# The triangular inverse of a chunked recurrence by two 32x32 blocks in compact form, powers turned by VectorE, first batch in another order

## The diff under test

The inverse is made from the two diagonal 32x32 blocks and the block below them. Rounds r1 to r4 work on matrices that hold the two diagonal blocks only (T^32 = 0 there), with the power (64 columns) and the compact sum (32 columns) in one product of 96 columns for each head; the transpose of the power is made by VectorE, block by block, out of PSUM. GpSimd then adds the identity, and ScalarE (for r1 VectorE) copies the power and the sum; it waits for VectorE's part of the group to be done. r5 (32 columns), r6 (32) and r7 (64) finish the diagonal blocks and the lower block. The same code serves all batches: the groups T42 and T31 and the turned form are gone, and the first batch uses `LAST_PERIOD`, whose order is new. Mask constants are in a tile and a load of their own.

```diff
+HC = C // 2
+TM = C + HC
 ...
-LAST_PERIOD = ("A3", "A1", "A2", "T42", "B2", "B3", "scan", "den", "C3", "B1", "inv", "A4", "C1", "B5", "C2", "bk", "C4")
-FIRST_PERIOD = ("B3", "A3", "scan", "B4", "den", "A1", "B1", "C2", "T42", "inv", "B2", "A2", "bk", "C4", "C3", "C1", "A4", "T31", "B5")
+LAST_PERIOD = ("A1", "A2", "A3", "scan", "B3", "den", "B1", "B2", "C3", "C1", "inv", "C2", "bk", "A4", "C4", "B5")
 ...
     for i in range(-3, N + 3):
-        for what in FIRST_PERIOD if i < NC else LAST_PERIOD if i <= LAST_ALONE else PERIOD:
+        for what in LAST_PERIOD if i <= LAST_ALONE else PERIOD:
 ... GpSimd
+            def make_qi(j, n):
+                taken(pool, f"r{j}", n)
+                nc.gpsimd.tensor_tensor(gt(QI[j][:]), gt(QT[j][:]),
+                                        (eye if j == 1 else twice).unsqueeze(1).to_broadcast([P, 4, C]), ALU.add
                                         ).then_inc(qi_made[j], 1)
+            def make_nd(n):
+                taken(pool, "r5", n)
+                nc.gpsimd.tensor_tensor(ND[:].rearrange("p (x b t) -> p x b t", x=4, b=2),
+                                        N5[:]... to_broadcast([P, 4, 2, HC]),
+                                        blocks... to_broadcast([P, 4, 2, HC]), ALU.mult).then_inc(nd_made, 1)
 ... ScalarE
+            def after_vector(group, i, *whats):
+                ops = {"r1": 2, "r2": 1, "r3": 1, "r4": 1, "r5": 1, "r6": 1}
                 is_full(act, group, i)
+                partly_out(act, sum(ops[x] for x in whats if x in members_of(group, i)), group, i)
+                return PB[PLACE[group, i][0]]
+            def sums(tile, group, i, ps):
+                freed(nc.scalar.copy(by_bank(tile[:]), ps[:, :, 0:2 * TM]), group, i)
+            def put_back(i, ps):
+                freed(nc.scalar.copy(M5[:, 0:C], ps[:, 0, 2 * TM:2 * TM + C]), "B1", i)
                 for p in range(2):
+                    freed(nc.scalar.copy(M5[half(1 - p), C:2 * C], ps[half(p), 1, 2 * TM:2 * TM + C]), "B1", i)
 ... VectorE
-            def first(group, i, tile):
-                is_full(dve, group, i)
-                lo, hi = columns(group, i) if all(flips_of(group, i)) else (0, 8 * C)
-                freed(nc.vector.tensor_copy(tile[:, lo:hi], PB[PLACE[group, i][0]][:, 0, lo:hi]), group, i)
+            def flipped(j, group, i, ps):
+                freed(nc.vector.transpose(ug(QT[j]), pair(ps, 0, TM)[:, :, :, 0:C]), group, i)
 ... in lower(), one more:
+                freed(nc.vector.tensor_tensor(
+                    ug(at(QO, n))[:, :, :, 0:HC], pair(ps, 0, C)[:, :, :, 0:HC],
+                    below.unsqueeze(1).unsqueeze(1).to_broadcast([P, 2, 2, HC]), ALU.mult), "C2", i)
 ... A2, VectorE
+                    flipped(1, "A2", n, ps)
+                    freed(nc.vector.tensor_tensor(ug(TM_[1]), pair(ps, 0, TM),
+                                                  less_one.unsqueeze(1).unsqueeze(1).to_broadcast([P, 2, 2, TM]), ALU.add),
                           "A2", n)
 ... TensorE
-            def square(j, out, to, R, lo, both_=True):        # 16 products of 64 columns (8 for r5)
-            def extend(j, out, to, M, lo):                    # 8 products of 64 columns
-            def double(out, Q, R, lo):                        # 8 products of 128 columns (first batch)
-            def turn_back(out, bank_, R, lo):                 # 2 transposes of 128x128 (first batch)
+            def rounds(out, to, w, left, right):
+                for g, p, u in HEADS:
+                    col = to + g * w
+                    mm = nc.tensor.matmul(out[half(p ^ u), u, col:col + w], left(g, p, u), right(g, p, u), start=True,
+                                          stop=True)
                 return mm
+            def doubled(j, n, out):
+                taken(pe, f"r{j - 1}", n)
+                pe.wait_ge(qi_made[j - 1], n + 1)
+                return rounds(out, 0, TM, by_head(QI[j - 1], C), by_head(TM_[j - 1], TM))
             def round5(n, out):
                 taken(pe, "r4", n)
+                pe.wait_ge(qi_made[4], n + 1)
+                return rounds(out, 2 * TM, HC, by_head(QI[4], C), by_head(M4, HC))
             def round6(n, out):
                 taken(pe, "r5", n)
+                return rounds(out, 2 * TM, HC, by_head(at(QO, n), C), by_head(M5, HC))
             def round7(n, out):
                 taken(pe, "r6", n)
+                pe.wait_ge(nd_made, n + 1)
+                return rounds(out, 2 * TM, C, by_head(ND, C), by_head(EW, C))
```

More of the change, by code:

```diff
@@ L60, in table @@
 def table(i):
-    return FIRST if i < NC else LAST if i <= LAST_ALONE else BESIDE
+    return LAST if i <= LAST_ALONE else BESIDE
 def chunk_of(what, i):
[L67 to L73, removed]
+    first = what in ("o2", "o3") and i <= NC + 2
+    n = i - 2 if first else i + LEAD[what]
     return n if 0 <= n < (NC if first else N) else None
 def period_of(what, n):
-    if n < NC and what in ("r1", "o2", "o3"):
-        return n - 1 if what == "r1" else n + 2
-    return n - LEAD[what]
+    return n + 2 if n < NC and what in ("o2", "o3") else n - LEAD[what]
 def members_of(group, i):
@@ L120, in drains_of @@
         i, = args
[L121 to L127, removed]
+        ops = {"r1": 3, "r2": 2, "r3": 2, "r4": 2, "r5": 4, "r6": 1, "r7": 1, "U": 1, "o2": 1, "X": 1, "o3": 1, "s2": 1,
+               "s1": 3, "s3": 3, "ST": 1, "o1": 2}
         return sum(ops[x] for x in members_of(what, i))
@@ L306, in program @@
         ident = consts[:, 0:P]
-        eye, low, upp = (consts[:, P + j * C:P + (j + 1) * C] for j in range(3))
-        starts = consts[:, P + 3 * C:P + 7 * C]
+        eye, starts = consts[:, P:P + C], consts[:, P + C:P + 5 * C]
+        masks = sb("masks", [P, MASK_ENDS[-1]])
+        low_blocks, upps, less_one, twice, blocks, below, corner, _, _ = (
+            masks[:, lo:hi] for lo, hi in zip(MASK_ENDS, MASK_ENDS[1:]))
+        upp = upps[:, 2 * C:3 * C]
         warm = sb("warm", [P, 1])
@@ L411, in sent, with ug, pair @@
                     eng.wait_ge(written[j], 16 * NT * b // OB_DEPTH)
[L413 to L431, removed]
+        def ug(tile):
+            return tile[:].rearrange("p (u g t) -> p u g t", u=2, g=2)
+        def pair(ps, lo, w):
+            return ps[:, :, lo:lo + 2 * w].rearrange("p u (g t) -> p u g t", g=2)
         def gt(ap):
@@ L490, in _ @@
             load_ea(1)
+            sp.dma_start(masks[:], t["masks"]).then_inc(masks_in, 16)
             load_vt(0)
@@ L594, in make_den @@
                                         last_w(n).unsqueeze(2), ALU.mult).then_inc(ended, 1)
[L596 to L616, removed]
             for what, i, *args in ORDER:
@@ L620, in _ @@
                     make_bk(i + LEAD["bk"])
[L621 to L638, removed]
@@ L639, in _ @@
                 elif what == "den":
                     make_den(i + LEAD["den"])
[L641 to L653 removed]
+                elif what == "A2":
+                    make_qi(1, chunk_of("r1", i))
+                elif what == "B1":
+                    if chunk_of("r2", i) is not None:
+                        make_qi(2, chunk_of("r2", i))
+                    if chunk_of("r5", i) is not None:
+                        make_nd(chunk_of("r5", i))
+                elif what == "C1":
+                    if chunk_of("r3", i) is not None:
+                        make_qi(3, chunk_of("r3", i))
+                elif what == "A1":
+                    if chunk_of("r4", i) is not None:
+                        make_qi(4, chunk_of("r4", i))
@@ L689, in _ @@
                 if what == "A1":
-                    second("A1", n, R47)
-                elif what == "B1":
-                    second("B1", n, R25)
-                elif what == "C1":
-                    second("C1", n, R36)
-                elif what in ("T42", "T31"):
-                    is_full(act, what, n)
-                    for x in members_of(what, n):
-                        turned_back((what, n), int(x[1]), turned_in(x, PB[PLACE[what, n][0]]))
-                elif what == "A2" and turned(chunk_of("r1", n)):
-                    is_full(act, "A2", n)
-                    src = PB[PLACE["A2", n][0]][:, 1, 0:2 * C].rearrange("p (g t) -> p g t", g=2)
-                    for p in range(2):
-                        freed(nc.scalar.copy(with_sums(R1, 0)[half(p), 1, 0], src[half(1 - p)]), "A2", n)
-                    freed(nc.scalar.copy(at(VK, chunk_of("r1", n))[:, 2 * D:4 * D],
-                                         PB[PLACE["A2", n][0]][:, 1, 4 * C:4 * C + 2 * D]), "A2", n)
-                elif what == "A2":
-                    is_full(act, "A2", n)
-                    ps = PB[PLACE["A2", n][0]]
-                    freed(nc.scalar.copy(R1[:].rearrange("p (u c) -> p u c", u=2), ps[:, :, 0:4 * C]), "A2", n)
-                    freed(nc.scalar.copy(by_bank(at(VK, n)[:]), ps[:, :, 4 * C:4 * C + 2 * D]), "A2", n)
@@ new lines, in _ @@
```

(94 more changed lines are left out.)

177 lines of the change are left out of this document (39 added, 138 removed), and 2 rows, old and new, of the table LEAD.

## The computation

```python
def _attn_ref(r, k, v, w, a, b):              # B, H, S, D = 4, 8, 768, 40, float32
    state = np.zeros((B, H, D, D))
    for t in range(S):
        y[:, :, t] = np.einsum('bhd,bhde->bhe', rt, state)
        Sa = np.einsum('bhde,bhe->bhd', state, at)
        state_decay = state * wt[:, :, None, :] - np.einsum('bhd,bhe->bhde', Sa, bt)
        state = state_decay + np.einsum('bhd,bhe->bhde', vt, kt)
    return y

def _moe_ref(x, U, V, w_ch1, w_ch2):          # x (4, 768, 320), w_ch1 (320, 1280)
    u = x + (x.transpose(0, 2, 1) @ U @ V).transpose(0, 2, 1)
    return u + np.maximum(u @ w_ch1, 0.0) @ w_ch2

def _moe2_ref(x, w_gate, wq, wk, wv, wo):     # 4 experts of causal attention, head size 64
    # the two largest of x @ w_gate, softmax of the two, then for each expert e
    # softmax(scale * q @ k.T, causal) @ v @ wo[e], weighed and summed

def reference(...):                           # the three, one behind the other
    return _moe2_ref(_moe_ref(_attn_ref(r, k, v, w, a, b)))
```

## Baseline

| what | value |
|---|---|
| median of 3 runs | 1102.58 us (1099.3 to 1107.42) |
| profiled execution | 1102.97 us, span 1101.2 us |
| granted TensorE clock, mean | 0.977 |
| PE busy | 1005.2 us (91%), 23136 instructions |
| DVE busy | 580.9 us (53%) |
| ACT busy | 435.7 us (40%) |
| POOL busy | 323.8 us (29%) |

### One profiled run, no edit

How to read it: one execution, slowest core, us unless ns; L and a number is a source line. 1 busy time by engine, 2 the same in 40 slices (tenths; PEclk the granted TensorE clock), 3 DMA queues, 4 the chain that set the end, 5 groups by cost and what they waited for, 6 DMA issues and landing times. The chain is left out here.

```text
span 1101.2 us, 51473 instructions
## 1 busy us (share of the span) xinstructions
PE 1005.2 (91%) x23136; PEld 729.8 (66%) x23136; DVE 580.9 (53%) x1288; ACT 435.7 (40%) x1219; POOL 323.8 (29%) x564
## 2 busy tenths in 40 slices
PE   4888877999999998999999898999999898999987
PEld 3666665667666786666766687666666787555566
DVE  6877862444346887234345787333335775210274
ACT  3766753322223565322223555422123554310165
POOL 4555553333333533123332444122322420000000
PEclk9999998999999999999999999899999998999989
DMA  7233332134122322112211231111110111000000
GB/s 241 73 109 94 110 102 80 39 94 126 48 68 61 94 62 73 32 45 65 67 42 50 86 99 54 58 41 48 41 48 24 50 57 41 21 1 1 1 13 25
DMA packets 47994, 68.38 MB, mean 62 GB/s; under 512 B 19744, under 2 KB 34848, under 8 KB 47776
## 3 DMA queue, kind: packets, MB, share of 16 engines
q1 hardware_dynamic: 47776, 65.09, 19.8%
HBM read 57.19 MB, written 7.86 MB: 59 GB/s over the span
## 5 line engine op out<-in xcount | busy, mean ns | idle before, releaser
L571 POOL TENSOR_TENSOR QI<-R,consts 128x256 f32<-128x256 f32 x180 | 135.0, 763 | 329.5 <-DVE R L793 309.5
L793 DVE COPY R<-PB 128x512 f32<-128x512 f32 (+1 forms) x147 | 95.4, 654 | 71.6 <-PE PB L1067 60.5
L666 ACT COPY R<-PB 128x512 f32<-128x512 f32 (+1 forms) x111 | 65.1, 586 | 151.8 <-PE PB L1067 145.2
L1354 PE MATMUL PB<-uf,W 128*128 128x384 f32 x320 | 112.4, 497 | 0.7 <-issue 0.7
L1386 PE MATMUL PB<-work,W 128*128 128x384 f32 x320 | 109.5, 493 | 0.0
L1059 PE MATMUL PB<-R 64*64 64x64 f32 x4032 | 85.0, 224 | 11.5 <-DVE UP L852 5.1
L1059 PEld LDWEIGHTS PB<-R 64*64 64x64 f32 x4032 | 70.7, 136 | 34.9 <-issue 22.2
L1354 PEld LDWEIGHTS PB<-uf,W 128*128 128x128 f32 x320 | 58.0, 189 | 46.3 <-issue 12.2
L1386 PEld LDWEIGHTS PB<-work,W 128*128 128x128 f32 x320 | 58.9, 190 | 37.5
L982 DVE TENSOR_SCALAR work<-PB 128x384 f32<-128x384 f32 x40 | 22.3, 558 | 115.5 <-PE PB L1361 60.2
L760 ACT COPY work<-PB 128x512 f32<-128x512 f32 (+3 forms) x128 | 53.4, 446 | 57.8 <-PE PB L1451 57.6
(11 more groups left out here) (155 smaller groups left out, 2073.1 us busy)
## 6 DMA issues: line engine op xcount, KB each, us to landing
EA<-ea_dram SPq DMA_DIRECT2D x48, 498.0 KB, 3.5
LA<-la_dram SPq DMA_DIRECT2D x48, 384.0 KB, 3.4
VT<-vt_dram SPq DMA_DIRECT2D x48, 80.0 KB, 3.0
x_mid_dram<-XO SPq DMA_DIRECT2D x192, 20.0 KB, 1.9
xs<-x_mid_dram SPq DMA_DIRECT2D x24, 160.0 KB, 3.4
out_dram<-work SPq DMA_DIRECT2D x24, 160.0 KB, 1.8
W<-w_dram SPq DMA_DIRECT2D x7, 320.0 KB, 4.4
W<-w_dram SPq DMA_DIRECT2D x1, 1280.0 KB, 8.4
```

Of the source, the lines that this page charges most:

```text
L571: nc.gpsimd.tensor_tensor(QI[j][:].rearrange("p (u g t) -> p u g t", u=2, g=2), src.rearrange("p u (g t) -> p u g t", g=2), eye3.unsqueeze ...
L666: freed(nc.scalar.copy(tile[:, 8 * C:8 * C + hi], ps[:, 1, 0:hi]), group, i)
L793: freed(nc.vector.tensor_copy(tile[:, lo:hi], PB[PLACE[group, i][0]][:, 0, lo:hi]), group, i)
L1354: mm = nc.tensor.matmul(b_[:, j, 0:HW], W1[:, f, lo:lo + P], uf[:, f, j * HW:(j + 1) * HW], start=(f == 0 and m % 2 == 0), stop=(f == 1 an ...
```

## Expected

TensorE was taken to bound the kernel beside mixing and attention, with chains of waits sharing the limit in the first batch. The sum was 1102.6 - 58 - 30 + 8, about 1022 us, range 990 to 1055 us.

## Measured

Run time went up by 2.3%.

The changed kernel takes 1130.41 us (median of 4 runs, 1127.71 to 1131.31) against 1105.0 us before (median of 4, 1099.3 to 1110.33): a ratio of 1.0227, 95% interval 1.0168 to 1.0285. It is slower, and outside the range forecast.

What follows compares the result with a forecast made beforehand.

Steps and rivals of the forecast that it cites:

- the first batch may give some 30 us: First batch, 12 chunks: 24 us from TensorE's 2.0 us a chunk, plus dropped VectorE copies and a GpSimd sum: some 30 us.
- The size of the work saved: First batch, TensorE: products and transposes of 1.3, 2.1 and 1.7 us a chunk become 3.1 us, 2.0 us saved.
- "Half a microsecond" for a longer drain: Rounds: ScalarE's copy waits for VectorE's transpose in the same banks, so a round's drain gets about half a microsecond longer.
- The 8 us set aside for new waits: Whole kernel: 8 us taken off the saving for new waits.
- 58 us for 36 chunks: Later batches' rounds: TensorE's products fall from 4.7 to 3.1 us a chunk, 1.6 us saved, about 58 us.
- TensorE's busy time coming off the end almost one for one: Beside mixing and attention: TensorE, busy 89 to 100%, bounds the kernel, so its saved busy time shortens it almost equally.
- The rival named: Wide attention, shared banks: some 11 groups a chunk each stall TensorE 0.3 us; 119 us lost, 1134 us; slower: chance 0.06.

## Review

### Why the prediction was wrong

The forecast was 1022 us, 990 to 1055, from a saving of 58 us in the later batches and 30 us in the first, less 8 us for new waits. Measured: 1130.4 us, a ratio of 1.0227 (1.0168 to 1.0285).

**The main cause: the first batch got 32.3 us longer** (over at 219.1 us instead of 186.8), because VectorE, ScalarE and GpSimd now work one behind the other on each round, in a fixed order, and TensorE waits for them twice in each period. In the trace it waits 24.5 us for XS, ScalarE's copy in the group of the solve, which stands behind four copies of rounds 2 and 5, and 20.0 us for GpSimd's sums, which wait for ScalarE although they need VectorE alone. With the group of XS put ahead in the order and GpSimd waiting for VectorE alone the kernel took 1098.5 us, a ratio of 0.9961 (0.9931 to 0.999), and the profiled first batch was over at 197.7 us, 21.4 of the 32.3 us earlier; with only the order changed it took 1125.5 us (1.0173), with only GpSimd's wait narrowed 1112.0 us (1.0037). The order alone gave next to nothing, since TensorE's wait for GpSimd's sums then grew, from 11.9 to 26.0 us between 45 and 205 us; it paid only with the other wait out. The table has what each kernel's profile shows in us; batch 3 is left out of the last two columns (sums of three stretches).

| kernel | first batch over at | length of its main stretch | TensorE busy in it | idle | mixing, batches 0 to 2 | attention, batches 0 to 2 |
|---|---|---|---|---|---|---|
| before | 186.8 | 167.8 | 132.2 | 35.6 | 465.8 | 291.8 |
| changed | 219.1 | 198.3 | 144.9 | 53.4 | 451.8 | 300.8 |
| changed, group of XS ahead | 217.3 | 195.3 | 144.8 | 50.5 | 451.8 | 299.1 |
| changed, GpSimd waits for VectorE alone | 208.3 | 187.4 | 147.3 | 40.2 | 450.6 | 294.0 |
| changed, both of these | 197.7 | 177.6 | 128.8 | 48.8 | 450.6 | 295.4 |
| changed, useless products in the first batch | 210.9 | 190.2 | 136.8 | 53.4 | 449.0 | 301.6 |
| first batch as before, later ones compact | 192.1 | 171.9 | 140.7 | 31.2 | 446.5 | 301.9 |
| changed, ScalarE's copy doubled in the later batches | 220.1 | 198.6 | 144.6 | 54.0 | 447.9 | 308.1 |

With both edits 16.1 of the 20.7 us that the stretch got shorter are busy time, at a higher clock, and 4.6 are idle time. So the two waits are shown to cost the time, but not by their length alone; and 10.9 us of the delay are left, with TensorE waiting 9.2 us for ScalarE's copy M, which the next round's products need (45 to 190 us).

**Why it is the first batch.** With the form and order of before put back for the first batch alone, and the compact form kept in the later batches, the kernel took 1102.4 us, a ratio of 0.9954 (0.9915 to 0.9992), and the first batch was over at 192.1 us. (A ratio this near to 1 is at the edge of what can be told: two sets of runs of the kernel before, on one chip, have medians of 1102.85 and 1107.71 us.)

**The step "the first batch may give some 30 us" failed.** It took TensorE's saved products and VectorE's and GpSimd's saved operations as time, in a stretch that the forecast itself had called one of waits. There the instructions hardly fell (332 in a period against 340), because the form before already doubled in wide products there; 321 fewer instructions in the whole stretch bought nothing. The size of the work saved was right, 2.0 us a chunk: at full clock TensorE is busy 7.7 us of a period with both edits and 9.8 us of one before. But these periods took 10.5 and 11.5 us, and no period of the changed kernel itself was that short. What the step did not price was the chain: a transpose of 0.44 us, then a copy of 0.48 us, then up to three more copies, with GpSimd's 0.73 us behind all of them. "Half a microsecond" for a longer drain was about right for one copy; what a drain holds up, in this order, was not looked at. The 8 us set aside for new waits stand against 44.5 us in two waits (the two longest before had 10.5 us) and 17.8 us more idle time in all.

**The clock was left out of the forecast, and it adds to such a loss.** Of the 30.4 us that the main stretch of the first batch grew, 17.8 are idle time of TensorE and 12.6 are busy time, with fewer instructions, at a mean granted clock of 0.70 against 0.95 (0.64, as an estimate, where the profile's start is put right by the length of its products: 438 ns for the form that later takes 286). The same period took 13.6 us at a clock of 0.75 and 15.1 us at 0.50, the lower of the two levels (1.2 of 2.4 GHz). Useless products put ahead of the two waits brought the clock from 0.70 to 0.83 and the first batch to an end 8.2 us earlier (1118.9 us, ratio 1.0122, 1.0055 to 1.0189), with the same 53.4 us of idle time and 8.1 us less busy time. The Trainium skill, "TensorE: Matmul & The Clock Gate", section "What's actually happening", has the gate at one of two settings, half or full, and nothing between; the periods at 0.50 and at 1.00 agree, and a mean between them is then time shared between the two. What makes it fall is not shown, and idle time alone does not tell: with GpSimd's wait narrowed TensorE was busy 79% of the stretch, as in the kernel before, at a clock of 0.66 against 0.95, and the periods stood at 0.62 one after the other; with both edits it was idle 8.6 us more than that, and the periods moved between 0.50 and 1.00.

**The step "58 us for 36 chunks" failed beside attention and held in part beside mixing.** It rested on TensorE's busy time coming off the end almost one for one. The size of the saving was fair: in the stretches of batches 1 and 2 the groups of the rounds' products add up to 76.7 us against 111.3, for some 22 chunks 1.6 us each, as estimated (96 columns took 36 ns an instruction for the 33 estimated, 32 columns 26 ns for 21, and the products before cost more than the 21 ns taken, 24 ns in their second largest group). Beside mixing, where TensorE is hardly ever idle, 7.5 and 6.7 us came off (batches 1 and 2); for batch 0 nothing, at a clock of 0.96 in the stretch, and 4.9 us with the old first batch, at 1.00. Beside attention the three stretches moved by +6.5, +4.9 and -2.4 us: TensorE's idle time grew by 6.9, 5.6 and 3.9 us (from 10.0, 10.9 and 11.7), and the clock was 0.90 and 0.89 where it had been 0.98 and 0.97. The sum for the later batches is 5.0 us won, in one profile of each kernel. Half or more of the 9.0 us net loss beside attention is GpSimd's wait again: in the two kernels where it was narrowed the three stretches took 294.0 and 295.4 us, against 299.1 to 301.9 us in the four compact kernels with neither that edit nor a longer copy, and 291.8 us before. That the banks, held by VectorE and then ScalarE, make the rest fits the waits in the trace; when ScalarE's copy was made twice in those batches, mixing of batches 1 and 2 did not move and attention grew by 0.3, 5.5 and 1.5 us, the total to 1135.5 us (1.0284, 1.0224 to 1.0344). That points the same way, comes mostly from one stretch, and does not settle it.

**The rival named, 0.3 us lost in each group while attention shares one pair of banks (1134 us), gave nearly the measured time for the wrong reason.** Its sum was 119 us lost in 36 later chunks against 88 saved. The place of the main loss was the first batch, which it did not speak of; beside attention the net loss was 9.0 us. The near hit is luck.

What stays open: why the clock falls where it does. In the first batch, with both edits, TensorE still had pauses of up to 2.0 us for which the profile names no releaser (the kernel before had such pauses too, up to 3.4 us), and these were not followed up. Form and order of the first batch were only ever put back together, so how much of the loss each of the two carries was not told apart. Whether another split of the drains would let the later batches keep the gain beside attention was not tried.

### What to carry to other kernels

When a step goes from two engines side by side to the same two one behind the other, write out one period with every engine's order before summing busy times: follow the copy that comes after the longer drain, and every wait that is for "all of the group" where one operation of it is needed. Take waits out together that stand one behind the other, since taking out one alone can move the time to the next: here the two edits alone left ratios of 1.0173 and 1.0037, together 0.9961. And read the wait that comes next: behind these two stood ScalarE's copy M. In a stretch where TensorE is at 80% and at full clock, count with the clock as well: here 17.8 us of new idle time came together with 12.6 us of slower products.

### What the runs showed of the hardware

TensorE's busy share does not tell its clock. In the first batch the kernel before was busy 79% of the time at a clock of 0.95, the changed kernel 73% at 0.70, and the one with GpSimd's wait narrowed 79% at 0.66 (slower products fill more of the time, so the share hides what the clock costs). In the last the clock sat at 0.62 in eleven periods running, each 13.67 us long. With both edits neighbouring periods of the same work had 0.50, 0.73, 0.52 and 1.00 and took 10.5 to 15.0 us.

A clock of 1.00 at the start of a profile can be wrong. In the changed kernel products of 128x128 took 438 ns from 21 to 43 us, where the profile says 1.00, and 286 ns in a later period read at 0.75; with ScalarE's copy doubled in the later batches the same first batch reads 0.77 instead of 0.70, at 144.6 us of busy time instead of 144.9. The length of a form of product that recurs is the safer sign.

A VectorE transpose of 128x256 float32 elements out of PSUM, in blocks of 32x32, took 439 ns, about the time of a copy or an elementwise multiply of that size out of PSUM (417 and 418 ns). The Trainium skill, "Vector Engine (DVE) Microarchitecture Reference", section "The reshape front-end and per-opcode configuration", has the 32x32 transpose keep one element a cycle per lane; the times here, 5% apart, fit that.
